# The experts' weights are split into high and low parts beside the batches' products, and loaded split

## The edit

The weights of all 8 experts are cut into 128 units of 128 x 512. From step 8 on, each step of the dense part handles one: it is loaded into one of four slots, ScalarE casts its high part, GpSimd subtracts for the low part over the raw unit, and both are stored to a new tensor in DRAM. The experts' part loads each expert's two layers, already split, into W by one transfer each, as soon as the products that read the slot are done. VectorE's splitting is taken out. he's raw and high copies are made in halves, raw first, and GpSimd subtracts in halves.

```diff
+    UNIT = 512
+    UNITS = 2 * K * FE // UNIT
+    SLOTS = 4
+    SPLIT_FROM = 8
+    NQ = E * UNITS
+    w_split = nc.dram_tensor("w_split", [E, P, EW], F32).ap()
-            spare = dense.enter_context(nc.sbuf_tensor("spare", [P, 4 * CH], F32R))
+            units = dense.enter_context(nc.sbuf_tensor("units", [P, SLOTS, 2 * UNIT], F32R))
...
+            def store_unit(q):
+                sp.wait_ge(unit_lo_made, q + 1)
+                sp.dma_start(w_split[q // UNITS, :, 2 * UNIT * (q % UNITS):2 * UNIT * (q % UNITS + 1)], unit[q % SLOTS]
+                             ).then_inc(unit_stored[q % SLOTS], 16)
+            def load_unit(q):
+                if q >= SLOTS:
+                    sp.wait_ge(unit_stored[q % SLOTS], 16 * (q // SLOTS))
+                sp.dma_start(unit_raw[q % SLOTS], raw_unit(q)).then_inc(unit_loaded[q % SLOTS], 16)
+            for c in range(SPLIT_FROM - 2, FC * B + FC // 2 + 1):
+                t, f = c // FC, c % FC
+                if 0 <= c - SPLIT_FROM - 1 < NQ:
+                    store_unit(c - SPLIT_FROM - 1)
+                if 0 <= c - SPLIT_FROM + 2 < NQ:
+                    load_unit(c - SPLIT_FROM + 2)
+                if 1 <= t and f == 0 and t + 1 < B:
                     sp.wait_ge(G_done, NB * t)
                     load_state(t + 1)
-                store_rows(t - 1)
+                if 1 <= t and f == 5:
+                    store_rows(t - 1)
+                if 1 <= t and f == 6 and t + 1 < B:
                     sp.wait_ge(x2_stored, ROWS_16 * t)
                     load_xT(t + 1)
+                if 1 <= t and f == 7 and t + 1 < B:
                     sp.wait_ge(sums_done, t + 1)
                     load_x(t + 1)
...
+            for i in range(SLOTS):
+                sp.wait_ge(unit_stored[i], 16 * (NQ // SLOTS))
             e = expert_at(0)
+            sp.wait_ge(h_done, FC * B)
+            load_W1(e, 0)
+            sp.wait_ge(h_done, FC * (B + 1))
+            load_W2(e, 0)
...
             e = expert_at(1)
+            sp.wait_ge(g_used, FC * (B + 1))
+            load_W1(e, 1)
+            load_W2(e, 1)
+            sp.wait_ge(tables_ready, 1)
+            for p in range(2, E):
+                i = p % 2
                 e = expert_at(p)
+                end = sp.value_load(ends_i[0:1, p - 2:p - 1], min_val=0, max_val=CAPT)
+                sp.wait_ge(w1_loaded[i], p // 2 * 16 + 16 * i)
+                sp.wait_ge(he_done, end + 1)
+                load_W1(e, i)
+                sp.wait_ge(w2_loaded[i], p // 2 * 16 + 16 * i)
+                sp.wait_ge(tile_done, end + 1)
+                load_W2(e, i)
...
+            def unit_lo_of(q):                          # GpSimd
+                pool.wait_ge(unit_hi_made, q + 1)
+                nc.gpsimd.tensor_tensor(unit_lo[q % SLOTS], unit_raw[q % SLOTS], unit_hi[q % SLOTS],
+                                        ALU.subtract).then_inc(unit_lo_made, 1)
...
+                if 0 <= c - SPLIT_FROM < NQ:            # GpSimd, before g_lo of step c
+                    unit_lo_of(c - SPLIT_FROM)
...
+            def unit_hi_of(q):                          # ScalarE, at the end of step c
+                act.wait_ge(unit_loaded[q % SLOTS], 16 * (q // SLOTS + 1))
+                nc.scalar.copy(unit_hi[q % SLOTS], unit_raw[q % SLOTS]).then_inc(unit_hi_made, 1)
...
-                nc.scalar.copy(he_hi, PHT).then_inc(he_hi_made, 1)
-                nc.scalar.copy(h_raw.rearrange("p (k s) -> p k s", k=KE), PHT).then_inc(he_raw_made, 1)
+                for i in range(2):
+                    cols = slice(HALF * i, HALF * (i + 1))
+                    nc.scalar.copy(h_raw[:, :, cols], PHT[:, :, cols]).then_inc(he_raw_copied, 1)
+                    act.wait_ge(he_raw_copied, n * 2 + (i - 1))
+                    nc.scalar.copy(he_hi[:, :, cols], PHT[:, :, cols]).then_inc(he_hi_made, 1)
...
-            for i in range(ECHUNKS):                    # VectorE
-                split_chunk(1, 1, i)
-            with dve.Fori(1, E // 2) as pair:
-                for s in range(2):
-                    e = pair * 2 + s
-                    end = dve.value_load(ends_i[0:1, ds(e - 2, 1)], min_val=0, max_val=CAPT)
-                    dve.wait_ge(he_done, end + 1)
-                    for i in range(ECH):
-                        split_chunk(e, s, i)
-                    dve.wait_ge(tile_done, end + 1)
-                    for i in range(ECH, ECHUNKS):
-                        split_chunk(e, s, i)
```

More of the change, by code:

```diff
@@ L48, in attention_moe_kernel @@
     ECH = K * FE // CH
-    ECHUNKS = 2 * ECH
-    RING = 4
     EW = 4 * K * FE
+    UNIT = 512
[3 more added lines that the diff above has]
+    NQ = E * UNITS
+    HALF = P // 2
     NB = F // 512
     assert C == 4 and K == 4 and H == 8 and PAIRS == 4 and NS == 32 and D == 64
-    assert TOK % P == 0 and DM == 512 and FE == CH and NB == 4 and FC == 4 * NB and WCH == FC // 2
+    assert TOK % P == 0 and DM == UNIT and FE == CH == 2 * UNIT and SPLIT_FROM + NQ <= FC * B + FC // 2 and NB == 4 and FC == 4 * NB and WCH == FC // 2
     LAG = 3
@@ L154, in attention_moe_kernel @@
         h_rows = th[:].rearrange("p b n -> p (b n)")
-        h_raw = u[:].rearrange("p b n -> p (b n)")
+        h_raw = u[:].rearrange("p b n -> p (b n)").rearrange("p (k s) -> p k s", s=P)
+        h_cols = th[:].rearrange("p b n -> p (b n)").rearrange("p (k s) -> p k s", s=P)
         sreadN = sb("sreadN", [P, 2, D], F32)
         staging = [Araw[:, 2048:3072], Araw[:, 3072:4096], xr[:, 0:1024], xr[:, 1024:2048]]
-        raw = [xn[:, 0:1024], xn[:, 1024:2048], sp1[:], xr[:, 0:1024]]
+        unit = [units[:, i, :].bitcast(F32) for i in range(SLOTS)]
+        unit_lo = [units[:, i, 0:UNIT] for i in range(SLOTS)]
+        unit_hi = [units[:, i, UNIT:2 * UNIT] for i in range(SLOTS)]
+        unit_raw = [units[:, i, 0:UNIT].bitcast(F32) for i in range(SLOTS)]
+        W1 = [W[:, EW * i:EW * i + EW // 2].bitcast(F32) for i in range(2)]
+        W2 = [W[:, EW * i + EW // 2:EW * (i + 1)].bitcast(F32) for i in range(2)]
         sT = sb("sT", [P, 2, PAIRS * NS], F32)
@@ L289, in attention_moe_kernel @@
         route_step = sem("route_step")
-        hi_made = sem("hi_made")
         shifted_logits = sem("shifted_logits")
@@ L310, in attention_moe_kernel @@
         put_loaded = sem("put_loaded")
-        raw_loaded = [sem(f"raw_loaded{i}") for i in range(RING)]
-        e0_hi_made = sem("e0_hi_made")
-        chunks_split = sem("chunks_split")
+        unit_loaded = [sem(f"unit_loaded{i}") for i in range(SLOTS)]
+        unit_hi_made = sem("unit_hi_made")
+        unit_lo_made = sem("unit_lo_made")
+        unit_stored = [sem(f"unit_stored{i}") for i in range(SLOTS)]
+        w1_loaded = [sem(f"w1_loaded{i}") for i in range(2)]
+        w2_loaded = [sem(f"w2_loaded{i}") for i in range(2)]
+        he_raw_copied = sem("he_raw_copied")
         gathers_begun = sem("gathers_begun")
@@ L323, in attention_moe_kernel @@
         he_turned = sem("he_turned")
-        he_raw_made = sem("he_raw_made")
         he_hi_made = sem("he_hi_made")
@@ L330, in attention_moe_kernel, with raw_unit, split_layer @@
         rows_stored = sem("rows_stored")
-        def expert_chunk_at(e, i):
-            return w_experts[ds(e, 1), i * P:(i + 1) * P, :].rearrange("o p n -> (o p) n")
+        def raw_unit(q):
+            e, i = q // UNITS, q % UNITS
+            return w_experts[e, i // 2 * P:(i // 2 + 1) * P, UNIT * (i % 2):UNIT * (i % 2 + 1)]
+        def split_layer(e, layer):
+            return w_split[ds(e, 1), :, EW // 2 * layer:EW // 2 * (layer + 1)].rearrange("o p n -> (o p) n")
         def wait_split(engine, n):
@@ L345, in chunk_lo @@
             return wout[:, (WCH + n) * CH:(WCH + n + 1) * CH]
[L347 to L353, removed]
         def G_banks(b, nb):
@@ L448, in expert_at, with load_W1, load_W2 @@
                 return sp.value_load(order_i[0:1, ds(p, 1)], min_val=0, max_val=E - 1)
-            e = expert_at(0)
[L451 to L458, removed]
+            def load_W1(e, i):
+                sp.dma_start(W1[i], split_layer(e, 0)).then_inc(w1_loaded[i], 16)
+            def load_W2(e, i):
+                sp.dma_start(W2[i], split_layer(e, 1)).then_inc(w2_loaded[i], 16)
+            for i in range(SLOTS):
+                sp.wait_ge(unit_stored[i], 16 * (NQ // SLOTS))
+            e = expert_at(0)
+            sp.wait_ge(h_done, FC * B)
+            load_W1(e, 0)
+            sp.wait_ge(h_done, FC * (B + 1))
+            load_W2(e, 0)
             sp.wait_ge(y_copied, NT)
@@ L467, in _ @@
             e = expert_at(1)
[L468 to L475, removed]
-                e = expert_at(p)
-                for i in range(ECHUNKS):
-                    sp.wait_ge(chunks_split, p * ECHUNKS + (i - RING + 1))
-                    sp.dma_start(raw[i % RING], expert_chunk_at(e, i)).then_inc(raw_loaded[i % RING], 16)
+            sp.wait_ge(g_used, FC * (B + 1))
[4 more added lines that the diff above has]
```

(80 more changed lines are left out.)

17 lines of the change are left out of this document (removed).

## The computation

```python
def attn(x, state):                     # x (8, 8, 512, 64), state (8, 8, 32, 64)
    a = softmax(x @ state.T / 8)        # per batch and head
    a2 = softmax(state @ x.T / 8)
    return concatenate([a @ state, a2 @ x], axis=2)      # 544 tokens a batch

def moe(x, w_in, w_out):                # x (4352, 512), w_in (512, 2048), w_out (2048, 512)
    h = x @ w_in
    return (h - np.tanh(h)) @ w_out

def moe2(x, w_gate, w1, w2):            # 8 experts, w1 (8, 512, 1024), w2 (8, 1024, 512)
    e = argmax(x @ w_gate); p = softmax(x @ w_gate)[e]
    return p * (relu(x @ w1[e]) @ w2[e])                 # each token by its own expert
```

## Baseline

| what | us |
|---|---|
| median of 3 runs | 1168.12 |
| profiled execution, its own time | 1165.36 |
| its span | 1163.6 |
| TensorE (PE) busy | 1147.0 (99%) |
| TensorE weight loads (PEld) busy | 912.0 (78%) |
| VectorE (DVE) busy | 702.6 (60%) |
| ScalarE (ACT) busy | 650.9 (56%) |
| GpSimd (POOL) busy | 522.3 (45%) |
| VectorE's predicated copy of u (line 1073), in the stretch 500 to 560 us | 0.951 shortest, 1.693 longest |
| DMA in the first fortieth of the span | 337 GB/s |
| DMA over the span | 77 GB/s, 89.72 MB in all |

### Profiler output for the unedited kernel

The page is one execution under the profiler, slowest core; times in us unless marked ns, Lnnn a source line. Parts: engine busy times, 40 slices in busy tenths (PEclk is TensorE's granted clock), DMA queues, the critical chain, the costliest instruction groups (busy, mean ns, idle before and its releaser), DMA issues.

```text
span 1163.6 us, 19863 instructions
## 1 busy us (share of the span) xinstructions
PE 1147.0 (99%) x6494; PEld 912.0 (78%) x6495; DVE 702.6 (60%) x949; ACT 650.9 (56%) x1139; POOL 522.3 (45%) x384
## 2 busy tenths in 40 slices
PE   7999999999999999999999999999999999999997
PEld 5777777777777777777778877888888888888886
DVE  6897887979888788788876676000605041391400
ACT  5777766776767767676655643333343333333432
POOL 5552334443344334433433445444545454554544
PEclk9999999999999999999999999999999999999999
DMA  9400303003012030030110436111524232362311
GB/s 337 138 1 1 112 1 93 20 2 111 1 39 74 1 110 3 12 99 1 38 55 14 132 100 199 36 45 45 161 70 139 80 128 91 117 219 82 98 36 43
DMA packets 54401, 89.72 MB, mean 77 GB/s; under 512 B 16833, under 2 KB 34883, under 8 KB 53317
## 3 DMA queue, kind: packets, MB, share of 16 engines
q1 hardware_dynamic: 35140, 68.76, 18.3%
q0 software_dynamic: 7568, 20.03, 5.1%
q10 hardware_dynamic: 11632, 0.15, 0.5%
HBM read 70.21 MB, written 20.02 MB: 78 GB/s over the span
## 4 chain that ended last, share of the span: by engine, by line
PE 95%; DVE 3%; ACT 1%; issue 1%; DMA 0%; POOL 0%; DVEq 0%; POOLq 0%; ACTq 0%
PE ps L1222 90%; PE ps L1521 3%; PE ps L1303 1%; DVE u L1073 1%; PE ps L1252 1%; DVE u L1075 0%; DVE u L1070 0%; DMA sT<-in_state_cols 0%; ACT u L707 0%; ACT u L704 0%; POOL g_lo L616 0%; ACT big L708 0%; DVE r L956 0%; DVE xx L892 0%; DVE order L1098 0%
## 5 line engine op out<-in xcount | busy, mean ns | idle before, releaser
L1222 PE MATMUL ps<-W,A 128*128 (+1 forms) x1872 | 447.0, 394 | 1.9 <-ACT A L752 1.3
L1222 PEld LDWEIGHTS ps<-W,A 128*128 128x128 f32 x1872 | 345.5, 188 | 71.7 <-issue 2.6
L616 POOL TENSOR_TENSOR g_lo<-u,g_hi 128x512 fp32r<-128x512 f32 (+1 forms) x144 | 178.5, 1240 | 381.8 <-PE ps L1222 270.1
L1222 PE MATMUL ps<-g_hi,wout 128*128 128x512 f32 x1024 | 338.0, 391 | 0.4 <-POOL g_lo L616 0.4
L1222 PEld LDWEIGHTS ps<-g_hi,wout 128*128 128x128 f32 x1024 | 192.2, 188 | 42.3 <-POOL g_lo L616 1.4
L1073 DVE COPY_PREDICATED u<-big,th 128x512 f32<-128x512 uint8 (+1 forms) x144 | 204.3, 1419 | 23.0 <-DVE u L1070 22.9
L1222 PE MATMUL ps<-A,G 128*128 128x512 f32 (+1 forms) x774 | 204.6, 399 | 6.2 <-DVE u L1075 5.1
L1222 PE MATMUL ps<-g_lo,wout 128*128 128x512 f32 x512 | 199.3, 389 | 0.0
L1222 PEld LDWEIGHTS ps<-A,G 128*128 128x128 f32 x774 | 138.7, 188 | 67.7 <-issue 32.8
L1059 DVE CAST W<-xn 128x1024 fp32r<-128x1024 f32 x28 | 21.5, 767 | 269.3 <-PE ps L1222 269.1
L704 ACT ACTIVATE u<-ps 128x512 f32<-128x512 f32 (+1 forms) x144 | 83.3, 579 | 136.0 <-PE ps L1222 120.5
(11 more groups left out here) (187 smaller groups left out, 1153.8 us busy)
## 6 DMA issues: line engine op xcount, KB each, us to landing
xn<-in_w_experts SPq DMA_DIRECT2D x32, 512.0 KB, 3.8
xr<-in_x_cols SPq DMA_DIRECT2D x16, 512.0 KB, 4.2
xn<-in_x_rows SPq DMA_DIRECT2D x8, 1024.0 KB, 7.2
x_rows<-xr SPq DMA_DIRECT2D x32, 256.0 KB, 4.2
sp<-in_w_experts SPq DMA_DIRECT2D x16, 512.0 KB, 3.9
xr<-in_w_experts SPq DMA_DIRECT2D x16, 512.0 KB, 4.4
win<-in_w_in SPq DMA_DIRECT2D x4, 1024.0 KB, 12.0
Araw<-in_w_out SPq DMA_DIRECT2D x6, 512.0 KB, 7.5
```

What stands on the lines that cost most here:

```text
L616: nc.gpsimd.tensor_tensor(g_lo[:, c % GR, 0:n], u[:, c % 2, 0:n], g_hi[:, c % GR, 0:n], ALU.subtract).then_inc(g_lo_made, 1)
L1222: return nc.tensor.matmul(o, l, r, start=start, stop=stop)
```

## Expected

TensorE was taken to bound the kernel where the change acts; -1 + 1.5 + 1.3 made about +2 us, and with the before median of 1168.12 judged high beside the profiled 1165.36, the forecast was 1169 us, range 1163 to 1179.

## Measured

Run time went up by 8.8%.

The changed kernel takes 1268.53 us (median of 4 runs, 1262.63 to 1278.49); the kernel before, timed beside it, 1166.67 us. The ratio is 1.0879, 95% interval 1.0804 to 1.0953: slower by about 102 us. The profiled execution took 1267.61 us, its span is 1265.6 us.

The account below looks back on a forecast made before the run.

Parts of the forecast that it names:

- took the part as won: Experts' part: relieving VectorE of the split returns at most 2.8 us at the hand-over; 1 us counted.
- half of the 337 GB/s: Batches: unit transfers, 768 KB a step of about 4.65 us, are some 170 GB/s, half of the page's 337.
- full overlap adds at most 2.6 us a batch: Batches: VectorE's predicated copies lengthen by at most 16 x 0.165 = 2.6 us, to some 89 us in 100.
- the buffers absorb it: Batches: two h buffers and three steps of lag should absorb most of VectorE's added time.
- 1693 ns: Batches: upper end of VectorE's predicated copy, from 951 ns, read as waiting for GpSimd; mean already 1528 ns.
- 1.5 were counted: All batches together: 1.5 us added, after the buffers and lag absorb most of the longer VectorE copies.
- ScalarE's added cast: Batches: a copy like its 635 ns cast per unit takes ScalarE from 70.45 to about 84 us in 100; fits.
- he's halves: Last tile: four half copies, about 2.3 us, precede the second product instead of one of 1018 ns; adds 1.3 us.
- the sum: Whole kernel: -1 at the hand-over, +1.5 in the batches, +1.3 in the last tile, about +2 us.
- little was to be won: Whole kernel: TensorE is busy nearly throughout, so only a small gap can be won, at most 2.8 us.
- the upper end of the range, 1179: Whole kernel: time between 1163 and 1179 us, 8 times in 10.
- The strongest rival named: Batches' second halves: TensorE held up 1.5 us in each of 8, 12 us, about 1180 us; slower overall given 0.29.

## Looking back

### Why the prediction was wrong

**What cost the time.** The kernel took 1268.53 us where the one before takes 1166.67, 102 us more, and 71.7 of them lie in the experts' part. The main cause is the new loads of split weights there: each layer comes as one 4096 KB transfer of 32 KB rows, and the 1 KB load of a tile's token list, issued beside it, took 11.2 us where it takes 1.7 alone. The gather waits for it, and TensorE for the gather: 49.9 us of idle time, and 17.2 us more in which TensorE was busy at a lower clock. Cut into paced pieces of 512 KB, each issued when the one before has landed, the waits for gathered rows all but vanish (0.4 us); with the rows alone cut to 4 KB they fell to 20.6 us. With paced pieces of 1024 KB and the same bytes they were nil, and the part took 498.6 us where it took 556.4 in the changed kernel and 484.7 before. So the queueing of small transfers behind large ones is shown to be the main cause. The other 26.8 us were lost in the batches, told below.

**The step that failed.** The prediction said that what is added lies in the batches, and did not price the experts' loads at all: a term put at nothing without a reason. It looked at VectorE, which was relieved, and took the part as won. The split form doubles the bytes of every expert, 4 MB a layer for 2. That by itself costs less: with all bytes in paced pieces of 1024 KB the part lost 14 us. What costs most is how they come: in one transfer they held the small loads, and in paced pieces of 512 KB TensorE waited 57 us for the weights themselves. A change that moves work from an engine to memory traffic has to be priced against the small transfers on the critical path that share the DMA engines.

**The clock.** The prediction had no term for it, since a kernel at 99% shows hardly any clock but the full one (4.8 us at the lower level, at its very end). Behind the long waits TensorE runs slow: in 1100 to 1124 us of the changed kernel the granted clock was 0.72 and TensorE busy in 9.27 of 24 us; in the next 8 us it was still 0.76, then 1.00. 24 matmuls that take 5.5 us took 7.4 us there. Over the kernel 23.7 of the 102 us are such busy time, 17.2 of them among the experts' tiles. A granted clock of 0.72 is a mean over a stretch of which part ran at the lower level, 1.2 GHz, and part at 2.4 GHz.

**Transfers in the batches: "half of the 337 GB/s", so they fit.** Wrong by the measure chosen. Between 160 and 600 us the mean was 198 GB/s, of which the kernel before moves 40, so the units added about what was estimated. But the row stores and x loads of a batch form a chain with little slack, and beside the units' transfers x's loads took 5.4 us to land (4.2 before), while SyncE issued them only behind a unit's store and load. With the transfers alone, hardly any cast or subtraction, the ninth group began 22.7 us late. With SyncE issuing rows and x first, four kernels with 4 KB rows began the ninth group 12.1 to 25.4 us late, where two with the old order were 29.6 and 34.8 late; with 32 KB rows the same move gave 4.8 us in one trace, less than the 13 us by which traces of the same batches differ.

**GpSimd's subtraction: full overlap adds at most 2.6 us a batch to VectorE, and the buffers absorb it.** The second half failed. VectorE's copies did not grow by more a batch than the 2.6 us: their mean was 1594 ns with the engines' work alone and 1515 before, 1.3 us over 16 copies. But the longest copy was not capped: I had read 1693 ns as the longest possible, and it is the length beside one subtraction; with a second and third following back to back it took 3.2 us. One such copy a batch was not absorbed: without transfers the engines' work lengthened a batch from 75.3 to 77.2 us, and with GpSimd's part taken out it was 75.3 again. With it the ninth group began 16.7 us late, where 1.5 were counted. The Trainium skill ("SBUF — State Buffer", section "Who interferes with whom") says that a VectorE instruction with two SBUF inputs contends with a GpSimd instruction that reads SBUF; its section "Summary: rules for kernel authors" says that the second one to issue is fully blocked until the first finishes. The trace agrees with the blocking: a copy that takes 0.74 us at its shortest ended 0.6 us behind the last subtraction. It does not agree with the end of it: the copy came while one subtraction ran and stood still through two more that began after it.

**What was right.** ScalarE's added cast costs nothing: with it alone the batches' period is that of the kernel before. he's halves cost 1.3 us at the end, as the sum had it (ratio 1.0011 with the halves put alone into the kernel before). And little was to be won: no wait of TensorE on VectorE's splitting stood in the experts' part. That should have made any added risk weigh more; the upper end of the range, 1179, had the stalls of the batches alone in it. The strongest rival named, 12 us from the batches by longer copies, a fuller ScalarE queue and late loads, was right in place for a quarter of the loss and half in size, and its ScalarE part was wrong; it could not have warned of the rest.

**What stays open.** Why a small load's first packet begins some 2.7 us later beside a large load, whatever the rows; how much of the batches' loss under transfers comes from each of the stores, the loads and SyncE's waits; and whether half the volume in one unpaced transfer would have spared the small loads, which no run tried.

### What to carry to other kernels

Before enlarging or merging background transfers, list the small transfers whose landing TensorE waits for, and price them at the length of the large one, not at their own; a mean GB/s says nothing about them. Cutting the large ones in pieces and pacing them trades one wait for another: 512, 1024 and 2048 KB gave 539, 499 and 537 us for the same part, where the kernel before takes 485, so the size is to be tried. A kernel whose TensorE is busy 99% of the time has nothing to win from relieving an idle one, and pays twice for a long stall, once in the wait and once in the clock behind it (78.3 and 23.7 us here). A part that is timed in one trace is compared with a second trace of the same code first: the batches of four kernels with the same code ended up to 13 us apart.

### What the runs showed of the hardware that was not expected

- A load of 1 KB, 128 rows of 8 bytes on ScalarE's queue, took 11.2 us beside one transfer of 128 rows of 32 KB on SyncE's, 6.2 us beside the same bytes in rows of 4 KB and 6.2 us in rows of 2 KB. Two such layers in a row of 32 KB rows held a put load for 18.25 us.
- While both queues had work, each packet of 8 bytes was followed by one row of 32 KB (64 packets to 65), by one of 4 KB (137 to 152) or by two of 2 KB (130 to 241). The Trainium skill ("DMA: Bandwidth & Descriptors", section "Queues, rings and completion order") says that a DMA engine takes turns between queues, a packet at a time and several descriptors to a packet. The traces agree with the turns and not with their size: a turn held one or two rows, as if bounded by some 4 KB, and of the small queue one row.
- The first packet of the small load began 3.7 to 4.1 us behind its issue in these three cases, and 0.95 to 0.97 us behind it when no load of W was under way.
- VectorE's predicated copy of 128 x 512 takes 0.74 us at its shortest, about 1.67 us beside one of GpSimd's subtractions and 3.2 us when two more follow it back to back.
